# One gate activation of the recurrence placed later in ScalarE's order

### Which function is being tuned?

```python
def _attn_ref(x, f_logit, lower_bound):            # x, f_logit: (2, 6080, 256)
    sig = 1.0 / (1.0 + np.exp(-f_logit))
    f = lower_bound[None, None, :] + (1.0 - lower_bound[None, None, :]) * sig
    i = 1.0 - f
    h = np.zeros((B, D), dtype=np.float32)
    for t in range(S):
        h = f[:, t] * h + i[:, t] * x[:, t]
        y[:, t] = h
    return y

def _moe_ref(x, w_in, w_out):                      # w_in (256, 2048), w_out (2048, 256)
    h = x @ w_in
    relu6 = np.clip(h + 3.0, 0.0, 6.0)
    g = h * relu6 / 6.0
    return (g @ w_out).astype(np.float32)
```

### What does the change do?

In block 0 of tiles 1 to 9, the gate of the next tile's first channel half moves from between the copy of P16 and the clip of C11 to between the clip of C22 and the first copy of y. The gate of q = 1 (tile 0) is written in the same line now and stays where it was.

```diff
                 copy_p16(q, n)
-                if j == 0 and t > 0 and more:
-                    make_gate(t + 1, 0)
                 if j == 1 and t > 0:
                     copy_y(t - 1, SECOND, 1)
...
                 clip_lower(q, C22, n)
                 if q == 0:
                     round_s3(2)
-                if q == 1:
-                    make_gate(1, 0)
+                if j == (0 if t > 0 else 1) and more:
+                    make_gate(t + 1, 0)
                 if j == 3 and more:
                     make_gate(t + 1, 1)
```

### What does the profiler show before the change?

How to read it: one execution, slowest core, us unless ns; L and a number is a source line. 1 busy time by engine, 2 the same in 40 slices (tenths; PEclk the granted TensorE clock), 3 DMA queues, 4 the chain that set the end, 5 groups by cost and what they waited for, 6 DMA issues and landing times.

```text
span 1005.4 us, 12907 instructions
## 1 busy us (share of the span) xinstructions
PE 989.1 (98%) x4372; PEld 820.2 (82%) x4372; DVE 808.0 (80%) x1149; ACT 730.8 (73%) x1230; POOL 221.2 (22%) x154
## 2 busy tenths in 40 slices
PE   7999999999999999999999999999999999999997
PEld 6877888888888888888888888888888888888886
DVE  6888788887888788788788788878878878887665
ACT  5766777777777877777777777777777777777665
POOL 2478024013113111211401311311121140131000
PEclk8999999999999999999999999999999999999999
DMA  7203002102100110110110210011011011001001
GB/s 246 80 0 102 22 22 64 44 18 64 42 22 21 43 63 22 43 63 5 60 47 17 64 42 22 22 43 64 21 43 63 3 61 42 1 1 42 1 1 43
DMA packets 13522, 42.38 MB, mean 42 GB/s; under 512 B 1424, under 2 KB 2192, under 8 KB 13456
## 3 DMA queue, kind: packets, MB, share of 16 engines
q1 hardware_dynamic: 13456, 41.56, 12.2%
HBM read 29.10 MB, written 12.45 MB: 41 GB/s over the span
## 4 chain that ended last, share of the span: by engine, by line
PE 93%; DVE 3%; POOL 1%; ACT 1%; issue 1%; DMA 1%; SPq 0%; ACTq 0%; POOLq 0%; DVEq 0%
PE y_ps L949 16%; PE y_ps L950 15%; PE y_ps L951 15%; PE x_ps L931 8%; PE x_ps L932 8%; PE x_ps L933 8%; PE v_ps L932 4%; PE v_ps L933 4%; PE v_ps L931 4%; PE z_ps L932 2%; PE z_ps L931 2%; PE z_ps L933 2%; PE y_ps L913 1%; PE y_ps L915 1%; PE y_ps L914 1%
## 5 line engine op out<-in xcount | busy, mean ns | idle before, releaser
L734 DVE TENSOR_TENSOR g_lo<-g,g_hi 128x512 fp32r<-128x512 f32 (+1 forms) x352 | 271.6, 772 | 42.0 <-ACT g_hi L508 41.2
L949 PE MATMUL y_ps<-g_hi,w_out_hi 128*128 128x512 f32 (+1 forms) x704 | 274.2, 389 | 1.6 <-DVE g_lo L734 1.6
L950 PE MATMUL y_ps<-g_lo,w_out_hi 128*128 128x512 f32 (+1 forms) x704 | 273.3, 388 | 0.0
L951 PE MATMUL y_ps<-g_hi,w_out_lo 128*128 128x512 f32 (+1 forms) x704 | 273.2, 388 | 0.0
L508 ACT CAST g_hi<-g 128x512 fp32r<-128x512 f32 (+1 forms) x352 | 208.9, 619 | 14.5 <-DVE g L729 14.3
L949 PEld LDWEIGHTS y_ps<-g_hi,w_out_hi 128*128 128x128 f32 x704 | 132.1, 188 | 31.0 <-ACT y_sb L518 2.3
L951 PEld LDWEIGHTS y_ps<-g_hi,w_out_lo 128*128 128x128 f32 x704 | 132.2, 188 | 26.8
L950 PEld LDWEIGHTS y_ps<-g_lo,w_out_hi 128*128 128x128 f32 x704 | 132.2, 188 | 26.4
L499 ACT ACTIVATE g<-v_ps,half 128x512 f32<-128x512 f32 (+1 forms) x88 | 60.5, 688 | 58.2 <-DVE v_ps L724 58.2
L499 ACT ACTIVATE g<-z_ps,half 128x512 f32<-128x512 f32 (+1 forms) x88 | 60.4, 686 | 51.6 <-DVE z_ps L712 50.4
L718 DVE TENSOR_TENSOR h_sb<-v_ps,h_sb 128x512 f32<-128x512 f32 (+1 forms) x88 | 60.6, 688 | 39.8 <-PE v_ps L933 39.6
(11 more groups left out here) (153 smaller groups left out, 1866.4 us busy)
## 6 DMA issues: line engine op xcount, KB each, us to landing
z_sb<-in_z SPq DMA_DIRECT2D x21, 512.0 KB, 3.5
x_sb<-in_x SPq DMA_DIRECT2D x21, 512.0 KB, 4.4
out_y<-y_sb SPq DMA_DIRECT2D x9, 1024.0 KB, 4.2
w_out_raw<-in_w_out SPq DMA_DIRECT2D x8, 256.0 KB, 8.3
w_in_raw<-in_w_in SPq DMA_DIRECT2D x6, 256.0 KB, 7.3
out_y<-y_sb SPq DMA_DIRECT2D x3, 512.0 KB, 2.6
z_sb<-in_z SPq DMA_DIRECT2D x2, 480.0 KB, 4.2
x_sb<-in_x SPq DMA_DIRECT2D x2, 480.0 KB, 4.0
```

Source lines behind the costliest of these rows:

```text
L734: nc.vector.tensor_tensor(g_lo[:, u, 0:n], g[:, u, 0:n], g_hi[:, u, 0:n].bitcast(F32), ALU.subtract).then_inc(g_lo_ready[u], 1)
L949: nc.tensor.matmul(out, w_out_hi[:, f, at], g_hi[:, u, 0:n], start=opens, stop=False)
L950: nc.tensor.matmul(out, w_out_hi[:, f, at], g_lo[:, u, 0:n], start=False, stop=False)
L951: return nc.tensor.matmul(out, w_out_lo[:, f, at], g_hi[:, u, 0:n], start=False, stop=closes)
```

### How long did it take before?

| | |
|---|---|
| time, median of 3 | 1006.08 us (1005.96 to 1007.54) |
| profiled execution, its own time | 1007.54 us |
| profiled execution, span | 1005.4 us |
| TensorE (PE) busy | 989.1 us, 98% |
| TensorE weight loads (PEld) busy | 820.2 us, 82% |
| VectorE (DVE) busy | 808.0 us, 80% |
| ScalarE (ACT) busy | 730.8 us, 73% |
| GpSimd (POOL) busy | 221.2 us, 22% |
| share of the chain that ended last | PE 93%, DVE 3%, POOL, ACT, issue and DMA 1% each |
| granted TensorE clock, mean | 0.996 |
| gates (L473) | 22, median 1228 ns |
| copies of y (L518) | 40, median 593 ns |

### Faster or slower?

| | before | changed |
|---|---|---|
| median | 1006.47 us | 1014.78 us |
| lowest to highest | 1005.96 to 1007.74 us | 1013.46 to 1015.12 us |
| profiled execution, its own time | 1007.54 us | 1013.79 us |
| profiled execution, span | 1005.4 us | 1011.6 us |

The account below looks back on a forecast made before the run. TensorE, busy 989.1 of 1005.4 us, was taken to set the time. Nine tiles losing 0.75 to 0.85 us each, less what loads running ahead hide, add 6.5 to 7.5 us to 1006.1 us: 1013.0 us, range 1008.5 to 1015.5.

Parts of the forecast that it names:

- Nothing to win in the old place: Old slot of the gate, block 0 of nine tiles: the gate already delays no matmul there, so moving it gains nothing.
- The lateness of the P1 copy: ScalarE, block 0 into block 1: gate plus one copy of y start the next P1 copy 0.83 us late.
- Where it is paid: TensorE's weight loads: 0.34 us absorbed, about 0.5 us lost at the P1 copy; whole 0.83 us reaches block 1's second y copy.
- The deduction for loads that run ahead: Loss per tile, 0.75 to 0.85 us, is less what weight loads running ahead hide; nine times that is 6.5 to 7.5 us.
- The way to end not slower: Block 0: y copies fall into ScalarE idle time, lateness absorbed as in block 3; 1006.1 us stays; same 0.09, faster 0.03.

### Why was the prediction right?

**Main cause.** In block 0 of nine tiles, the change put a 1.23 us ScalarE pass, the gate, behind the C22 clip. There it stands, together with a copy of y, in front of the C12 and C21 clips, and the copy of the next block's first product (the P1 copy) comes behind these. The P1 copy became 0.84 us late and the two copies of y behind it about as late, and TensorE's weight loads stopped for all three. TensorE lost 0.82 to 0.84 us in each of the nine tiles and 7.6 us from the first block to the last. The medians differ by 8.3 us, with an interval of 6.3 to 9.0 us. No trace explains the other 0.7 us. The start-up ahead of the first tile scatters by more than that (last section), and in the two profiled executions it was 1.3 us shorter in the changed kernel, so that their spans differ by only 6.2 us. Against 16 later runs of the kernel before (median 1007.01 us) the difference is 7.8 us.

**Nothing to win in the old place: right.** TensorE's matmuls had one idle gap of 0.4 us in 850 us, and the old slot coincided with a time when ScalarE waits for VectorE anyway. ScalarE's timeline ahead of the C11 clip (L499) and the next product copy (L488), first before, then changed:

```profile
344.62 0.67 ACT L499 ACTIVATE g<-z_ps,half 128x512 f32<-128x512 f32 x1
345.71 0.59 ACT L488 COPY h_sb<-x_ps 128x512 f32<-128x512 f32 x1 [0.41 <-PE x_ps L933]
```

```profile
344.77 0.69 ACT L499 ACTIVATE g<-z_ps,half 128x512 f32<-128x512 f32 x1 [0.83 <-DVE z_ps L710]
346.07 0.59 ACT L488 COPY h_sb<-x_ps 128x512 f32<-128x512 f32 x1 [0.61 <-PE x_ps L931]
```

With the gate gone from there, ScalarE waits 0.83 us for the C11 add and 0.20 us more for the product. The product copy starts 4.76 us after the P1 copy of its block in both kernels. The old slot cost nothing because it used up these waits. Behind the new slot, up to the next P1 copy, ScalarE had waited only 0.37 and 0.18 us.

**The lateness of the P1 copy, forecast as 0.83 us: right, measured 0.84 us.** The kernel before held the experiment already: in block 3 a gate stood in just this slot. Its distance from gate to P1 copy, 3.76 us, plus one copy of y at 0.47 us, gives 4.23 us; the changed kernel shows 4.24 us. The second copy of y was forecast to fit into ScalarE's wait for the C21 add, and did: 0.36 us of that wait were left. With the first copy of y moved behind the clip, and nothing else changed, the lateness fell to 0.36 us, the loss to 0.39 us a tile and the kernel to 1009.67 us.

**Where it is paid: right, with one size a little off.** The prediction gave about 0.5 us at the P1 copy, and at the copies of y the rest, of 0.83 us together. With those copies cut to 8 columns the tiles lost 0.35 us, and the last tile, which has no moved gate, gained 0.10 us. By subtraction a tile lost about 0.45 us at the P1 copy and 0.49 us at the copies of y, less the 0.10 us that the kernel before had been losing at the second of them: 0.84 us. The load that needs the P1 copy waited 0.57 us in the changed kernel. TensorE's matmuls there:

```profile
352.44 0.39 PE L949 MATMUL y_ps<-g_hi,w_out_lo 128*128 128x512 f32 x1
352.98 0.50 PE L929 MATMUL x_ps<-op_hi_odd_top,w_hi 128*128 128x512 f32 x1
353.31 0.39 PE L930 MATMUL x_ps<-op_lo_odd_top,w_hi 128*128 128x512 f32 x1
```

The third starts only 0.41 us later than it would have in step (353.31 us against 352.44 plus twice 0.227 us). Part of a load's wait costs no matmul time, because loads run ahead: this load would have started 0.23 us before its matmul. The Trainium skill, "Perfetto Trace Analysis", section "Tensor Engine Instruction (MATMUL, LD_WEIGHTS)", says that TensorE can pull weight loads ahead of matmuls in flight while ScalarE and VectorE are strictly first in, first out. The traces agree: in step each load starts while the matmul before its own is in flight (352.08 us, between matmuls at 351.86 and 352.31 us, in the kernel before), and on ScalarE the P1 copy of the changed kernel, whose product ends at 351.47 us in the trace, did not overtake the C21 clip that was waiting until 351.76 us.

**Which stop sets the sum.** In three kernels the load behind the second copy of y in block 1 started late by nearly what the tile lost. It was 0.80 to 0.82 us late in the changed kernel, where a tile lost 0.82 to 0.84 us; 0.34 to 0.35 us with the first copy of y behind the clip, where a load hardly waited for the P1 copy (lost 0.38 to 0.39 us); and 0.38 us with half the gate left in the old place (lost 0.38 to 0.40 us). So the last stop of the block sets the sum, and the stop at the P1 copy is a part of it rather than an addition to it. The P1 stop decides alone only where the copies of y are no longer late, as when they move 8 columns. No run removed the stop at the P1 copy and left the lateness of the copies of y.

**The deduction for loads that run ahead: too cautious.** Nine times 0.75 to 0.85 us is 6.8 to 7.7 us; the prediction took a deduction off and said 6.5 to 7.5 us, 1013.0 us in all, which is 6.9 us. The traces show 7.6 us. The kernel before already stopped at its second copy of y in block 1, with the head start of that load used up, so ScalarE's lateness there (0.80 to 0.82 us) came through in full. The full 0.83 us times nine, 7.5 us, would have been the better sum. The median came out 1.8 us above the forecast: 0.7 us is this deduction, 0.4 us a higher median of the kernel before (1006.47 against 1006.08 us), and 0.7 us the part that no trace explains.

**The way to end not slower: did not come.** Absorption as in block 3 failed for the reason given against it, that TensorE has only 0.34 us to spare. There the P1 copy comes 3.76 us after the gate, just in time: it ends at 382.79 us, and the load that needs it starts at 382.84 us, 0.05 us later than in step. Here a copy of y makes it 4.24 us.

**VectorE was not the path's end.** One of its instructions, the C21 add, lies on the path from the gate to the P1 copy. Its scan started 2.46 us after TensorE's next P1 product (350.63 to 353.09 us) instead of 1.33 us (350.27 to 351.60 us), so it was late too, but nothing on the path waited for it. Cutting the scan from 1.28 to 0.24 us left the kernel at 1014.41 us.

### What carries over to other kernels?

When an operation moves within one engine's order, look for another iteration where the same kind of operation already stands in the target slot, measure from it to the next point that another engine waits for, and add what else stands in between; here that gave the delay within 0.01 us. Where several stops follow each other, the last of them sets the loss, so look there for what a repair can win. An operation is free where its engine waits anyway: read the idle time in brackets behind the old slot and behind the new one before moving it. And if the pacing engine is "98% busy" in both profiles, compare the start of the same instruction in successive blocks, and read the waits of its weight loads; the busy share shows neither.

### What did the runs show of the hardware?

- A wait of the weight load is only partly a wait of the matmul: 0.57 us of waiting moved the next matmul but one by 0.41 us, and the wait of 0.23 us in the kernel before cost about 0.1 us (354.35 to 354.65 us is 0.30 us where 0.227 us is usual, and the last tile gained 0.10 us without it).
- ScalarE's time for the affine pass has a large fixed part: 1.14 us from start to start for 1024 columns, 0.70 us for 512, so by estimate 0.26 us that do not shrink with the columns. Two halves cost 0.26 us more than the whole. For a copy out of PSUM the fixed part is smaller: 0.48 us for 512 columns, 0.12 us for 8.
- The part ahead of the first tile differed between profiled executions, in code that no edit touches: the first P1 copy of the tiles started between 97.3 and 99.0 us. The lower the granted TensorE clock from 10 to 20 us, the later it started in all six: the clock was 0.83 of full speed in the changed kernel (97.3 us) and with the copies of y cut to 8 columns (97.5 us), 0.72 with half the gate moved (97.7 us; there it was 0.94 in the first 10 us, and 1.00 in the others), 0.66 with the short scan (98.5 us) and in the kernel before (98.7 us), and 0.54 with one copy of y moved (99.0 us). A share below 1 means that TensorE spent part of that stretch at 1.2 GHz instead of 2.4 GHz. Its busy time in the first 10 us, 6.0 to 7.1 us, does not follow that order, so the traces do not show what made the clock differ.
